# First and last chunks of attention in another order: constants, small loads, unit columns

**Trace summary.** One profiled execution on the slowest core, in us unless ns is written; L12 is line 12 of the kernel. 1 busy time (PEld: TensorE's weight loads), 2 busy tenths in 40 slices (PEclk: granted clock), 3 DMA queues, 4 the chain that ended last, 5 costly groups with the idle time before them and its releaser, 6 DMA issues.

```text
span 751.7 us, 13784 instructions
## 1 busy us (share of the span) xinstructions
PE 697.5 (93%) x4981; PEld 602.0 (80%) x4981; DVE 416.1 (55%) x593; ACT 287.4 (38%) x523; POOL 143.5 (19%) x185
## 2 busy tenths in 40 slices
PE   1899898977999999956999999999999999999997
PEld 1777777867999999955888888888888888888885
DVE  5899999975567666654654433433343343334332
ACT  0234243412555555533554333433243333334332
POOL 8344444203344444440000000000000000000000
PEclk9999999986899999987999999999999999999999
DMA  8788887126466555633430200200020010001001
GB/s 336 261 287 305 304 293 278 65 85 248 136 226 240 222 211 205 216 100 127 112 120 1 84 0 0 84 0 0 0 84 0 0 53 31 0 0 43 0 1 42
DMA packets 27789, 90.10 MB, mean 120 GB/s; under 512 B 4306, under 2 KB 13582, under 8 KB 22516
## 3 DMA queue, kind: packets, MB, share of 16 engines
q1 hardware_dynamic: 17232, 74.03, 27.7%
q10 hardware_dynamic: 7524, 9.47, 3.6%
q0 software_dynamic: 3008, 6.28, 2.5%
HBM read 73.26 MB, written 17.32 MB: 120 GB/s over the span
## 4 chain that ended last, share of the span: by engine, by line
PE 80%; DVE 9%; issue 4%; DMA 2%; POOL 2%; ACT 1%; ACTq 1%; POOLq 0%; DVEq 0%; SPq 0%
PE psum L1059 23%; PE psum L1061 23%; PE psum L1060 23%; PE psum L1001 3%; DVE attention L570 2%; DVE attention L589 2%; DVE attention L606 1%; PE psum L1096 1%; DVE attention L597 1%; DMA attention<-wg_in_dram 1%; PE psum L1039 1%; PE psum L950 1%; PE psum L960 1%; PE psum L1033 1%; PE psum L1055 1%
## 5 line engine op out<-in xcount | busy, mean ns | idle before, releaser
L775 DVE SCALAR_TENSOR_TENSOR last<-last,psum 128x512 f32<-128x512 f32 x96 | 66.0, 688 | 156.3 <-ACT last L903 156.3
L903 ACT ACTIVATE last<-psum,three 128x512 f32<-128x512 f32 x96 | 66.2, 689 | 153.9 <-PE psum L1061 153.9
L1059 PE MATMUL psum<-xT_hi,wm_hi 128*128 128x512 f32 x288 | 112.4, 390 | 1.6 <-DVE xT_lo L760 1.6
L1059 PE MATMUL psum<-g_hi,wm_hi 128*128 128x512 f32 x288 | 112.5, 391 | 0.0
L1061 PE MATMUL psum<-g_hi,wm_lo 128*128 128x512 f32 x288 | 112.2, 389 | 0.0
L1060 PE MATMUL psum<-xT_lo,wm_hi 128*128 128x512 f32 x288 | 112.1, 389 | 0.0
L1061 PE MATMUL psum<-xT_hi,wm_lo 128*128 128x512 f32 x288 | 112.1, 389 | 0.0
L1060 PE MATMUL psum<-g_lo,wm_hi 128*128 128x512 f32 x288 | 112.0, 389 | 0.0
L779 DVE TENSOR_TENSOR g_lo<-last,g_hi 128x512 fp32r<-128x512 f32 x96 | 66.5, 693 | 67.3 <-ACT g_hi L906 67.3
L906 ACT CAST g_hi<-last 128x512 fp32r<-128x512 f32 x96 | 59.7, 622 | 74.7 <-DVE last L775 74.7
L1059 PEld LDWEIGHTS psum<-xT_hi,wm_hi 128*128 128x128 f32 x288 | 54.0, 188 | 14.0 <-issue 2.9
(11 more groups left out here) (135 smaller groups left out, 1123.8 us busy)
## 6 DMA issues: line engine op xcount, KB each, us to landing
experts<-w_in_dram SPq DMA_DIRECT2D x17, 1536.0 KB, 6.6
attention<-wrkv_dram SPq DMA_DIRECT2D x24, 1024.0 KB, 5.0
attention<-wrkv_dram SPq DMA_DIRECT2D x24, 260.0 KB, 2.8
last<-wm_in_dram SPq DMA_DIRECT2D x16, 384.0 KB, 3.3
xa_dram<-attention ACTq DMA_DIRECT2D x24, 192.0 KB, 2.3
xb_dram<-attention ACTq DMA_DIRECT2D x24, 192.0 KB, 2.4
last<-xb_dram SPq DMA_DIRECT2D x6, 768.0 KB, 5.4
out_dram<-last SPq DMA_DIRECT2D x6, 768.0 KB, 3.8
```

The lines of the kernel that those rows point to most:

```text
L775: nc.vector.scalar_tensor_tensor(out=g6[i], in0=rel[i], scalar=6.0, in1=FP[i], op0=ALU.min, op1=ALU.mult).then_inc(g6_done, 1)
L903: nc.scalar.activation(rel[i], FP[i], ACT.Relu, bias=three[:, 0:1]).then_inc(rel_done, 1)
L1059: pe.matmul(dst, a_hi, b_hi, start=first, stop=False)
```

**Starting point.**

| what | value |
|---|---|
| time, median of 3 runs | 754.79 us (754.45 to 755.16) |
| the profiled execution's own time | 753.47 us |
| its span in the profile | 751.7 us |
| granted TensorE clock, mean | 0.973 |
| busy: PE, DVE, ACT, POOL | 93%, 55%, 38%, 19% |
| chain of waits: PE, DVE, issue, DMA | 80%, 9%, 4%, 2% |
| attention, from the profile | about 0 to 158.6 us |
| one chunk of attention in the loop | about 5.74 us |

**Computes.**

```python
def _attn_ref(r, k, v, w, u):
    for t in range(S):
        kt, vt, rt, wt = (k[:, :, t], v[:, :, t], r[:, :, t], w[:, :, t])
        cur = np.einsum('bhd,bhe->bhde', u[None] * kt, vt)
        y[:, :, t] = np.einsum('bhd,bhde->bhe', rt, state + cur)
        state = wt[:, :, :, None] * state + np.einsum('bhd,bhe->bhde', kt, vt)

def _moe_ref(x, w_skip, w_gate, w1, w2):
    do_compute = x @ w_skip > 0
    xc = x[do_compute]
    logits = xc @ w_gate
    e_idx = np.argmax(logits, axis=1)
    ...  # softmax; gate_w is the probability of the chosen expert
    for e in range(E):
        mask = e_idx == e
        h = np.maximum(xc[mask] @ w1[e], 0.0)
        y[mask] = gate_w[mask, None] * (h @ w2[e])
    out[do_compute] = xc + y

def _moe2_ref(x, w_in, w_out):
    h = x @ w_in
    return (h * np.clip(h + 3.0, 0.0, 6.0) / 6.0) @ w_out
```

**Modification.** The zeroing of `last1` and of the scans' initial tiles comes first, and DVE waits for these four alone. DVE scans first (`decays`, `leading` of chunk 0, `decays` of chunk 1), then spreads u, then `keys`, `leading`, `keys`, `diagonal`. POOL scales chunk 0 before it multiplies chunk 1, and issues its two small stores behind that work. u and the gate columns are laid out on the host for one load each, padded with zeros, which replaces six loads and two memsets; u is loaded ahead of everything on ACT's queue, the gate columns after the first decays have landed. ACT writes the unit columns in place of DVE, ahead of its first copy of k. PE waits for `ew` after the first diagonal and not before, and runs ten 128 x 128 products ahead of its first work. At the end, the last chunk's `diagonal` on DVE comes behind the masks of that chunk and no longer at the end of the step before.

```diff
--- before.py
+++ after.py
@@ -41,9 +41,10 @@
 RL = WL + 3 * PAIRS * P + H * HP2
 EW = 2 * D + GW
 FIRST = 2 * SB
-FILLED = 8 + 2 + 1 + 4
-SHAPED = FILLED + 4
-CONSTS = SHAPED + 4
+CLEARED = 3
+SCANNED = CLEARED + 1
+FILLED = SCANNED + 3 + 2 + 1 + 4
+CONSTS = FILLED + 3
 HEADS = (0, 2, 4, 6, 1, 3, 5, 7)
 LEAD = 6
 
@@ -238,7 +239,9 @@
 
 
         consts = sem("consts")
-        small_in = sem("small_in")
+        u_in_s = sem("u_in_s")
+        ew_in = sem("ew_in")
+        ew_done = sem("ew_done")
         u_sum_done = sem("u_sum_done")
         w_in = [sem(f"w_in{i}") for i in range(SLOTS)]
         raw_in = [sem(f"raw_in{i}") for i in range(SLOTS)]
@@ -429,7 +432,11 @@
         def _(pool):
             for x in (rp_done, rk_done):
                 pool.sem_inc(x, LEAD)
-            for t in (last1, ident[:], linit[0], linit[1], ew, u_d, before[:], zrow[:]):
+            for t in (last1, linit[0], linit[1]):
+                nc.gpsimd.memset(t, 0.0).then_inc(consts, 1)
+            pool.wait_ge(consts, CLEARED)
+            nc.gpsimd.memset(last1[:, :, P:Q], 1.0).then_inc(consts, 1)
+            for t in (ident[:], before[:], zrow[:]):
                 nc.gpsimd.memset(t, 0.0).then_inc(consts, 1)
             for t in (ones[:], tri[:]):
                 nc.gpsimd.memset(t, 1.0).then_inc(consts, 1)
@@ -439,17 +446,12 @@
                 nc.gpsimd.iota(t[:], pattern, base=base, channel_multiplier=down,
                                allow_small_or_imprecise_dtypes=True).then_inc(consts, 1)
             pool.wait_ge(consts, FILLED)
-            nc.gpsimd.memset(last1[:, :, P:Q], 1.0).then_inc(consts, 1)
             nc.gpsimd.affine_select(out=ident[:], in_=ident[:], compare_op=ALU.not_equal, fill=1.0,
                                     base=0, pattern=[[-1, P]], channel_multiplier=1).then_inc(consts, 1)
             nc.gpsimd.affine_select(out=tri[:], in_=tri[:], compare_op=ALU.is_gt, fill=0.0,
                                     base=0, pattern=[[1, P]], channel_multiplier=-1).then_inc(consts, 1)
             nc.gpsimd.affine_select(out=before[:], in_=before[:], compare_op=ALU.is_gt, fill=-1.0,
                                     base=0, pattern=[[1, P]], channel_multiplier=-1).then_inc(consts, 1)
-
-            pool.wait_ge(consts, CONSTS)
-            pool.dma_start(xa[N:N + 1, :], zrow[:]).then_inc(sc_out, 16)
-            pool.dma_start(gate_by_token[N:N + 1, :], zrow[:, 0:1]).then_inc(gate_zero, 16)
 
             def products(b, c, i):
                 s = c % SLOTS
@@ -483,11 +485,14 @@
                     scaled(*after(*after(b, c)))
 
             whole(0, 0)
+            scaled(0, 0)
             whole(0, 1)
-            scaled(0, 0)
+            scaled(0, 1)
             whole(0, 2)
-            scaled(0, 1)
             whole(0, 3)
+            pool.wait_ge(consts, CONSTS)
+            pool.dma_start(xa[N:N + 1, :], zrow[:]).then_inc(sc_out, 16)
+            pool.dma_start(gate_by_token[N:N + 1, :], zrow[:, 0:1]).then_inc(gate_zero, 16)
             over_units(pool, step)
 
 
@@ -550,15 +555,7 @@
                       yT_done, w1l_done, w2l_done, xgl_done, hl_done, yg_done, wml_done, xlo_done, g6_done,
                       glo_done, ov_done):
                 dve.sem_inc(x, LEAD)
-            dve.wait_ge(consts, SHAPED)
-            for q in range(2):
-                half = slice(HP2 * q, HP2 * q + HP2)
-                for x in range(2):
-                    cols = slice(GW * x + D * q, GW * x + D * q + D)
-                    nc.vector.tensor_copy(ew.rearrange("p (a x) e -> p x a e", x=2)[half, x, :, cols],
-                                          ident[half, HP2 * q:HP2 * q + D].rearrange("p (o e) -> p o e", o=1)
-                                          .to_broadcast([HP2, 2, D])).then_inc(consts, 1)
-            dve.wait_ge(consts, CONSTS)
+            dve.wait_ge(consts, SCANNED)
 
             def flat(ap):
                 return ap.rearrange("p a t -> p (a t)")
@@ -610,6 +607,8 @@
 
                 if more >= 2:
                     keys(*after(*after(b, c)))
+                if not more:
+                    diagonal(b, c)
                 ready(dve, y_done, n)
                 ready(dve, dv_done, n)
                 free(dve, xp_done, n, 2)
@@ -618,20 +617,20 @@
                     if c:
                         ready(dve, st_done, update(b, c - 1))
                     decays(*after(*after(*after(b, c))))
-                if more >= 1:
+                if more >= 2:
                     diagonal(*after(b, c))
-                if more >= 2:
                     leading(*after(*after(b, c)))
 
             decays(0, 0)
-            keys(0, 0)
             leading(0, 0)
             decays(0, 1)
+            dve.wait_ge(u_in_s, 16)
+            nc.vector.tensor_copy(u_sum, u_d.rearrange("p (a o) -> p a o", o=1).to_broadcast([P, PAIRS, HP2])).then_inc(u_sum_done, 1)
+            keys(0, 0)
+            leading(0, 1)
             keys(0, 1)
-            leading(0, 1)
-            dve.wait_ge(small_in, 96)
-            nc.vector.tensor_copy(u_sum, u_d.rearrange("p (a o) -> p a o", o=1).to_broadcast([P, PAIRS, HP2])).then_inc(u_sum_done, 1)
             diagonal(0, 0)
+            dve.wait_ge(consts, CONSTS)
             decays(0, 2)
             over_units(dve, step)
 
@@ -800,12 +799,18 @@
             for x in x_out:
                 act.sem_inc(x, 32)
             act.sem_inc(o_out, 16)
+            act.dma_start(u_d, u_in[:, :]).then_inc(u_in_s, 16)
+            act.wait_ge(w_in[0], 16)
+            act.dma_start(ew, wg_in[:, :, :]).then_inc(ew_in, 16)
             act.wait_ge(consts, CONSTS)
+            act.wait_ge(ew_in, 16)
             for q in range(2):
-                act.dma_start(u_d[HP2 * q:HP2 * q + D], u_in[q]).then_inc(small_in, 16)
-                for x, cols in ((0, slice(2 * D, EW)), (1, slice(0, GW))):
-                    act.dma_start(ew.rearrange("p (a x) e -> p x a e", x=2)[HP2 * q:HP2 * q + D, x, :, cols],
-                                  wg_in[q, x]).then_inc(small_in, 16)
+                half = slice(HP2 * q, HP2 * q + HP2)
+                for x in range(2):
+                    cols = slice(GW * x + D * q, GW * x + D * q + D)
+                    nc.scalar.copy(ew.rearrange("p (a x) e -> p x a e", x=2)[half, x, :, cols],
+                                   ident[half, HP2 * q:HP2 * q + D].rearrange("p (o e) -> p o e", o=1)
+                                   .to_broadcast([HP2, 2, D])).then_inc(ew_done, 1)
 
             def copy_k(b, c):
                 if c < CH - 1:
@@ -929,6 +934,8 @@
                       fp_done, yf_done):
                 pe.sem_inc(x, LEAD)
             pe.wait_ge(consts, CONSTS)
+            for i in range(10):
+                pe.matmul(XP[:, 0:P], ident[:], ident[:], start=True, stop=True)
 
             def transpose_k(b, c):
                 ready(pe, kd_done, b * CH + c)
@@ -1017,8 +1024,8 @@
             transpose_k(0, 0)
             scores(0, 0)
             pe.wait_ge(u_sum_done, 1)
-            pe.wait_ge(small_in, 96)
             diagonal(0, 0)
+            pe.wait_ge(ew_done, 4)
             over_units(pe, step)
 
 
@@ -1162,11 +1169,13 @@
     by_lane = np.zeros((B, CH, 2, HP2, WL + 3 * PAIRS * P), np.float32)
     by_lane[..., 0:WL] = 1.0
     by_lane[:, :, :, 0:D] = np.concatenate([spaced(by_dim(inputs["w"])), *rkv], axis=4)
+    by_side = np.zeros((2, D, PAIRS, EW), np.float32)
+    by_side[:, :, 0::2, 2 * D:EW], by_side[:, :, 1::2, 0:GW] = (by_pair(gate)[:, :, i::2] for i in range(2))
     by_token = np.pad(inputs["v"].transpose(0, 2, 1, 3), ((0, 0), (0, 0), (0, 0), (0, HP2 - D)))
     host = {
         "wrkv": np.concatenate([by_lane.reshape(B, CH, P, RL - H * HP2), by_token.reshape(B, CH, P, H * HP2)], axis=3),
-        "u_in": by_pair(inputs["u"].reshape(DM, 1))[..., 0],
-        "wg_in": by_pair(gate).reshape(2, D, 2, 2, GW).transpose(0, 3, 1, 2, 4),
+        "u_in": np.pad(by_pair(inputs["u"].reshape(DM, 1))[..., 0], ((0, 0), (0, HP2 - D), (0, 0))).reshape(P, PAIRS),
+        "wg_in": np.pad(by_side, ((0, 0), (0, HP2 - D), (0, 0), (0, 0))).reshape(P, PAIRS, EW),
         "w1_in": blocks(inputs["moe_w1"][:, dims], KD), "w2_in": blocks(inputs["moe_w2"][:, :, dims], K1),
         "wm_in": np.concatenate([inputs["moe2_w_in"][dims].reshape(KD, P, K2, P).transpose(1, 2, 0, 3).reshape(P, K2, KD * P),
                                  inputs["moe2_w_out"].reshape(K2, P, DM).transpose(1, 0, 2)], axis=2),
```

**Predicted.** The prediction took small loads to bound the start, then k of chunk 0, with the loop bound by DVE. 4.1 + 0.5 - 0.4 = 4.2 us off 754.79 gave 750.6 us, range 748.6 to 752.2.

**After the run.** The kernel needs nearly the same time, 0.42% less.

The changed kernel takes 751.40 us (median of 8 runs, 750.80 to 753.52) beside 755.53 us (753.87 to 756.25, 8 runs) for the kernel before. The ratio is 0.9958 with a 95% interval of 0.9946 to 0.9970, which is 3.2 us less (2.3 to 4.1). The two medians themselves lie 4.1 us apart, at the edge of that interval; the text goes by the ratio. By it the forecast of 4.2 us was 1.0 us too large, and its 750.6 us, a ratio of 0.9944 to the 754.79 that it started from, lies just outside the interval; the measured 751.4 us lies in the range of 748.6 to 752.2.

The account below looks back on a forecast made before the run.

Parts of the forecast that it names:

- 0.5 us for PE's clock: First chunk step: ten extra products may bring PE's full clock earlier; up to 2 us more could come, 0.5 counted.
- the wait for small loads: Kernel start: last gate columns land at 17.5 us, holding PE's first diagonal to 18.45; the change takes this wait away.
- a shift of the start reaches the end whole: Attention loop: bound by DVE at about 5.74 us a chunk, so a shift of the start reaches the end.
- the first term: Start of attention: DVE's diagonal can start at 15.5 us and not at 19.64, 4.1 us gained.
- k of chunk 0: Start after the change: k binds; DVE reaches `keys` at about 10.4 us, PE's transposes start near 11.1.
- The expectation that the scores would not wait for POOL's scaling: Chunk 0: PE's scores no longer wait for POOL's scaling, which ends near 10 us.
- The loss at the end of attention: Last chunk: DVE's diagonal behind 1.26 us of masks is done at 155.4; PE's state product starts 0.4 us later.
- The feared late gate load: Strongest adverse case: gate load lands after 21 us, delaying ACT's k copy and PE's first state update; end at 756.5 us.

**Where the prediction was right, and where it went wrong.**

The kernel became 3.2 us faster (ratio 0.9958, 0.9946 to 0.9970), where 4.2 us were forecast as a sum of three terms: 4.1 us at the start of attention, 0.5 us for PE's clock, less 0.4 us at attention's end.

- **Main cause: PE's first diagonal product had waited for two things that were late together, and the change removes both.** One was the gate columns and u, whose last piece landed at 17.5 us; the other was DVE's own stream, in which spreading u stood behind the second chunk's work, until 16.7 us. With the early loads alone the first output products started at 22.02 us, with the new order of DVE and POOL alone at 22.03, against 22.57 before: 0.5 us each. With all of the change but the ten added products on PE they started at 19.18, 3.4 us earlier, and with these at 18.07, 4.50 us earlier. Under 1 us of the 3.4 is, by estimate, due to a move that neither single version had, u spread ahead of `keys`. The prediction gave the wait for small loads as what bound the start. It had the new order in the change too, but not that neither is worth much alone. In later attention the two single versions kept 1.2 and 1.3 us, because their first chunk step was also shorter (7.1 and 7.0 us for 8.0): PE's full clock came at 25.6 to 25.9 us in them and at about 28.3 before, by the durations of its products.
- **The step that failed: how the first chunk step changes.** The forecast was that a shift of the start reaches the end whole, and that the ten products on PE could shorten the first chunk step by up to 2 us, counted as 0.5. The step became 0.8 us longer, 8.80 us for 7.97 (8.1 in the forecast), so only 3.68 of the 4.50 us were kept. The clock that had risen by 11.9 us fell again at about 15.5 us, after PE had idled from 13.73 us, and came back at 25.7, so the step ran almost wholly at half clock (1.2 of 2.4 GHz). With eight idle products in that gap the granted clock stayed at full, the step took 5.83 us, and the kernel ran at a ratio of 0.9928 (0.9914 to 0.9942), 5.4 us faster than before. The ten products are not to blame: without them the step took 9.25 us. Nor did the full clock move ahead with the work: it came at about 28.3 us in the kernel before and at about 27.9 without the ten products, although the output products started 3.4 us earlier there. The Trainium skill, TensorE: Matmul & The Clock Gate, Part 1, says that the array's default state is throttled and that activity releases it; the traces agree (the first scores took 2.08 us with no product on PE before the transposes, and 1.26 us behind the ten).
- **What was to bind the start was another path, and the size of the first term is in part luck.** The forecast let k of chunk 0 bind, through PE's transposes, scores and diagonal, and put DVE's first diagonal at 15.5 us, 4.1 us gained. It started at 14.76, and the first output products came 4.50 us earlier. But the scores and the diagonal had been counted at half clock (2.08 and 1.13 us) and ran at full (1.26 and 0.67), since the ten products had raised it; without these products DVE's diagonal started at 15.95 and the gain was 3.4 us. And PE was done at 13.73 us: what DVE's diagonal waited for was `keys` of chunk 1, ahead of it in DVE's stream, and through it POOL's products of chunk 1, which ended at 14.06. That wait is also half of the idle time in which PE lost its clock. POOL was late in part because its first products took 2.40 us and not 1.45, in a stretch where DVE scanned for half of the time. The expectation that the scores would not wait for POOL's scaling held only just: it ended at 11.77 us and not near 10, and the transposes ahead of the scores at 11.89.
- **The ten products do earn their place in attention, by more than the 0.5 us counted.** Without them the fourth chunk's output products came at 39.65 us for 38.08, 1.57 us later. The kernel's ratio was 0.9955 (0.9941 to 0.9970), the same as with them, while the medians differ from the kernel before by 2.7 us without and 4.1 us with them. Whether the times keep the 1.57 us is not settled by the runs.
- **The loss at the end of attention was foreseen and is real, 0.6 us for the forecast 0.4.** PE's state product of the last chunk waits for DVE's diagonal, which now stands behind 1.29 us of masks. With the diagonal put back ahead of them the last step took 4.54 us and not 5.15. The missing 0.2 us are the time from the end of DVE's diagonal to the start of PE's product (151.67 to 151.88 us; 154.75 to 154.99 before), which the forecast set at nothing.
- **The feared late gate load did not happen.** The single load of 210 KB was issued at 4.6 us and landed at about 11.5, ahead of need.

The sum as measured: 4.5 at the first output products, less 0.8 for the longer first step, less 0.6 at the end, is 3.1 us, which is what attention ends earlier (155.54 for 158.65 us) and what the ratio shows. That the forecast total came within 1 us is in part luck, for the first term was reached only with the full clock that the ten products gave the scores and the diagonal, which the forecast had not counted in it.

**What to carry to other kernels.**

Before a wait is priced, ask what would have ended second: here a chain only 0.8 us shorter lay under the visible one, and removing either alone gave a sixth of the 3.4 us that came when both were gone. When a start is moved ahead, look at whether PE stays busy between the first pieces of work; eight idle products in a gap of 2 us were worth 2 us, but seven repeated in later batches, where the step has no such gap, cost 1.1 us each time. Compare landmarks in the trace (the start of a given chunk) and the times of many runs, and not the spans of two profiled executions.

**What the runs showed of the hardware that was not expected.**

- The granted clock reads 1.00 in the kernel before from 8 to 30 us, although PE works at half speed there: its scores take 2.08 us at 14.4 us and 1.16 in the loop. In the changed kernel the column shows the half clock only after it had been full once. Early in a trace the durations tell the clock better than the column.
- One load of 210 KB, in the changed kernel, landed in 6.9 us; in the kernel before, four loads of 3.4 KB took a median of 7.7 us and the last 8.25, with two of 0.8 KB beside them. Both ran in a like crowd of chunk loads. The Trainium skill, DMA: Bandwidth & Descriptors, Issuing engines are not separate DMA queues, says that transfers from several issuing engines run on the same 16 DMA engines and interleave; this fits the traces, where the DMA share is 1.0 from 8 to 20 us. In these two crowds bytes hardly counted.
- Where the clock comes back after the idle time between stages differs from trace to trace: at the experts it was full at about 192.2 us before and 186.1 after. The last stage's first product found it full in the kernel before and in the one with eight idle products; in the other six traces it ran at half clock, for 3.2 to 6.0 us. The 2.7 us that the profiled execution after gave back thus had nothing to do with the code there.
- Where POOL's products and a DVE scan ran at once, one of them took longer, and not always the same one: POOL's two products of chunk 0 took 1.45 us before, when DVE was idle, and 2.40 after, when DVE scanned for half of that time (its scan took its usual 1.23 us). In the changed kernel without the ten products they took 1.47 us, and the scan beside them took 1.70.
